# Attention and two expert mixtures on one core: the places of the second batch's attention steps and of three kinds of operand splits inside the first job

**Profiler page.** One profiled execution on the slowest core, in us unless ns is written; L12 is line 12 of the kernel. 1 busy time (PEld: TensorE's weight loads), 2 busy tenths in 40 slices (PEclk: granted clock), 3 DMA queues, 4 the chain that ended last, 5 costly groups with the idle time before them and its releaser, 6 DMA issues.

```text
span 1608.4 us, 22241 instructions
## 1 busy us (share of the span) xinstructions
PE 1585.1 (99%) x9064; PEld 1434.2 (89%) x9064; DVE 902.6 (56%) x1347; ACT 680.5 (42%) x1056; POOL 655.9 (41%) x534
## 2 busy tenths in 40 slices
PE   8799999999999999999999999999999999999999
PEld 7688999899899999989989899898999989999897
DVE  6756554654555564865555555556555555554553
ACT  5635343543443453434344443444434434343341
POOL 5524335343334452333433434544343333433331
PEclk9999999999999998999999999999999999999999
DMA  9532212121212121122212213122321221212221
GB/s 173 108 84 66 86 59 66 53 92 53 66 53 92 53 66 53 53 76 69 66 58 87 66 53 92 55 64 71 113 66 54 91 66 53 92 54 65 68 77 40
DMA packets 150229, 115.54 MB, mean 72 GB/s; under 512 B 22632, under 2 KB 120936, under 8 KB 150128
## 3 DMA queue, kind: packets, MB, share of 16 engines
q1 hardware_dynamic: 150128, 114.13, 24.5%
HBM read 110.96 MB, written 3.15 MB: 71 GB/s over the span
## 4 chain that ended last, share of the span: by engine, by line
PE 95%; DVE 3%; ACT 1%; issue 1%; POOL 0%; DVEq 0%; POOLq 0%; ACTq 0%
PE banks L598 30%; PE banks L600 30%; PE banks L599 30%; PE banks L685 1%; PE banks L535 1%; PE banks L523 1%; PE banks L551 1%; DVE k_bd L991 0%; DVE banks L1054 0%; DVE s_lo L1029 0%; PE banks L677 0%; PE banks L691 0%; ACT s_hi L827 0%; PE banks L579 0%; PE banks L594 0%
## 5 line engine op out<-in xcount | busy, mean ns | idle before, releaser
L479 POOL TENSOR_TENSOR w_lo<-w_raw,w_hi 128x1024 fp32r<-128x1024 f32 x96 | 311.9, 3249 | 723.4 <-ACT w_hi L832 723.4
L598 PE MATMUL banks<-t_lo,s_hi 128*128 128x384 f32 x1344 | 455.9, 339 | 1.9 <-DVE h_lo L1058 1.1
L600 PE MATMUL banks<-t_hi,s_lo 128*128 128x384 f32 x1344 | 452.2, 336 | 0.0
L599 PE MATMUL banks<-t_hi,s_hi 128*128 128x384 f32 x1344 | 451.8, 336 | 0.0
L598 PE MATMUL banks<-w_lo,h_hi 128*128 128x512 f32 x1152 | 449.7, 390 | 0.0
L599 PE MATMUL banks<-w_hi,h_hi 128*128 128x512 f32 x1152 | 448.8, 390 | 0.0
L600 PE MATMUL banks<-w_hi,h_lo 128*128 128x512 f32 x1152 | 448.5, 389 | 0.0
L861 ACT ACTIVATE part<-banks 128x384 f32<-128x384 f32 x384 | 188.9, 492 | 597.2 <-PE banks L600 597.0
L1054 DVE TENSOR_TENSOR banks<-banks,part 128x384 f32<-128x384 f32 x384 | 206.9, 561 | 303.8 <-ACT part L861 172.2
L865 ACT ACTIVATE h_hi<-banks 128x384 fp32r<-128x384 f32 x384 | 186.4, 492 | 256.9 <-DVE banks L1054 256.9
L1076 DVE SCALAR_TENSOR_TENSOR rows<-banks,gate,rows 128x512 f32<-128x512 f32 x258 | 189.0, 748 | 172.4 <-PE banks L600 172.4
(11 more groups left out here) (102 smaller groups left out, 658.2 us busy)
## 6 DMA issues: line engine op xcount, KB each, us to landing
w_raw<-in_moe_w SPq DMA_DIRECT2D x192, 256.0 KB, 3.1
w_raw<-in_moe_w SPq DMA_DIRECT2D x48, 1024.0 KB, 5.4
q_in<-in_q SPq DMA_DIRECT2D x8, 384.0 KB, 5.5
k_in<-in_k SPq DMA_DIRECT2D x8, 384.0 KB
out_x<-rows SPq DMA_DIRECT2D x12, 256.0 KB, 2.8
v_bd<-in_v SPq DMA_DIRECT2D x16, 184.0 KB, 6.8
v_bd<-in_mem_v SPq DMA_DIRECT2D x16, 48.0 KB
v_bd<-in_v SPq DMA_DIRECT2D x32, 4.0 KB, 6.1
```

Of the source, the lines that this page charges most:

```text
L479: pool.tensor_tensor(out=w2_lo[at][:, fs, :], in0=w2_raw[:, fs, :], in1=w2_hi[at][:, fs, :].bitcast(F32), op=ALU.subtract).then_inc(w2_lo_ ...
L598: pe.matmul(out_, lhs_hi, rhs_lo, start=start, stop=False, skip_group_check=chained)
L599: pe.matmul(out_, lhs_hi, rhs_hi, start=False, stop=False, skip_group_check=chained)
L600: return pe.matmul(out_, lhs_lo, rhs_hi, start=False, stop=stop, skip_group_check=chained)
```

**Starting point.**

| | us |
|---|---|
| median of three runs | 1611.72 |
| the profiled execution, its own time | 1610.58 |
| its span | 1608.4 |
| TensorE busy | 1585.1 (99%) |
| VectorE busy | 902.6 (56%) |
| ScalarE busy | 680.5 (42%) |
| GpSimd busy | 655.9 (41%) |
| TensorE busy in 0 to 50, 50 to 100, 100 to 150 us | 41.04, 42.77, 46.86 |
| TensorE busy in 150 to 200, 200 to 250, 250 to 300 us | 50.00, 50.00, 50.00 |
| one product, start to start (126.31 to 127.35) | 1.04 |

**Reference program.**

```python
for c in range(S // 32):                      # attention, chunk of 32 queries, context -16 .. +8
    scores = scale * q_c @ concat(mem_k, k_ctx).T
    a = softmax(scores)
    out[:, :, c_start:c_end] = a @ concat(mem_v, v_ctx)
x = out as (1536, 512)
...
for e in range(4):                            # first mixture; the second has 8 experts
    h = np.maximum(x @ w1[e], 0.0)            # (1536, 512) @ (512, 1024)
    out += p[:, e:e + 1] * (h @ w2[e])        # (1536, 1024) @ (1024, 512)
...
```

**Patch.**

- The eight-places rule of the units is replaced by tables: unit 4's turned probabilities go from place 3 to 4, its attend from 5 to 7, its turned x from 7 to 11; unit 5's scores go from place 8 to 11 and its later steps from 11, 13, 15 to 15, 16, 17; unit 6's scores go from 16 to 17; unit 7's scores go from 24 to 23, its turned x from 31 to 34 (the end). Q and K of units 5 to 7 are turned at other places too.
- At one place, turned x now comes ahead of scores on TensorE; on ScalarE the exponentials come ahead of the copies and part saves of the place.
- The splits of the first projection's weights stand at places of their own: quarter 1 at place 4; quarters 2 and 3 at 14 and 18, in the second projection; quarter 4 at 28 (ScalarE) and 29 (VectorE).
- Of quarter 1's low part VectorE makes three of the seven slices and GpSimd four; a semaphore tells TensorE (third product of quarter 1) and the load of the next weights.
- GpSimd makes the first two sums of quarter 1's weights before it waits for unit 3; its sum for quarter 4 and the copy for unit 7 stand ahead of a split of the second projection's weights. SyncE issues the load of quarter 4's weights ahead of unit 7's v.

```diff
@@ -204,7 +204,7 @@
         small_loaded = sem("small_loaded")
         w1_loaded, w2_loaded = sem("w1_loaded"), sem("w2_loaded")
         s_step, s_summed = sem("s_step"), sem("s_summed")
-        s_hi_ready, s_lo_ready = sem("s_hi_ready"), sem("s_lo_ready")
+        s_hi_ready, s_lo_ready, s_lo_by_pool = sem("s_hi_ready"), sem("s_lo_ready"), sem("s_lo_by_pool")
         w2_hi_ready, w2_lo_ready = sem("w2_hi_ready"), sem("w2_lo_ready")
         t_summed, t_hi_ready, t_lo_ready = sem("t_summed"), sem("t_hi_ready"), sem("t_lo_ready")
         t_early_summed, t_early_hi, t_early_lo = sem("t_early_summed"), sem("t_early_hi"), sem("t_early_lo")
@@ -247,15 +247,16 @@
         EARLY = [(q, i) for q in (0, 1) for i in range(PRODUCTS)] + [(-1, t) for t in range(ST)] + [
             (q, i) for q in (2, 3) for i in range(PRODUCTS)]
         LATER = 4
-        W2_SPLIT = {5: (0, 0), 8: (0, 1), 23: (1, 0), 26: (1, 1)}
-        UNIT_AT = {u: 8 * (u - PAIRS) - 3 for u in range(PAIRS, UNITS)}
-        TURN_Q = {at - 4: u for u, at in UNIT_AT.items() if u > PAIRS}
-        TURN_K = {at - 1: u for u, at in UNIT_AT.items() if u > PAIRS}
-        SCORES = {at + 3: u for u, at in UNIT_AT.items()}
-        EXPS = {at + 4: u for u, at in UNIT_AT.items()}
-        TURN_PROBS = {at + 6: u for u, at in UNIT_AT.items()}
-        ATTEND = {at + 8: u for u, at in UNIT_AT.items()}
-        TURN_X = {at + 10: u for u, at in UNIT_AT.items()}
+        W2_SPLIT = {5: (0, 0), 8: (0, 1), 23: (1, 0), 30: (1, 1)}
+        SPLIT_S_HI = {4: 1, 14: 2, 18: 3, 28: 4}
+        SPLIT_S_LO = {4: 1, 14: 2, 18: 3, 29: 4}
+        TURN_Q = {1: 5, 12: 6, 18: 7}
+        TURN_K = {6: 5, 16: 6, 21: 7}
+        SCORES = {0: 4, 11: 5, 17: 6, 23: 7}
+        EXPS = {1: 4, 13: 5, 18: 6, 25: 7}
+        TURN_PROBS = {4: 4, 15: 5, 19: 6, 27: 7}
+        ATTEND = {7: 4, 16: 5, 20: 6, 29: 7}
+        TURN_X = {11: 4, 17: 5, 23: 6, 34: 7}
 
         block = ctx.enter_context(nc.Block())
 
@@ -311,6 +312,8 @@
                 src = weights(n)[0].rearrange("(c p) f -> p c f", p=P)
                 if quad:
                     sp.wait_ge(s_lo_ready, quad)
+                if quad == 2:
+                    sp.wait_ge(s_lo_by_pool, 1)
                 for odd in (1, 0):
                     f = 2 * j + odd
                     at = 0 if odd else 2
@@ -351,8 +354,8 @@
             load_w2(1)
             load_qk(7)
             load_v(6)
+            load_w1(4)
             load_v(7)
-            load_w1(4)
             load_w1(5)
             load_w2(2)
             for quad in range(LATER, ALLQ):
@@ -397,15 +400,22 @@
                 made[0] += 1
                 pool.wait_ge(v_ones, 2 * made[0])
 
-            def sum_s(quad):
-                a21, a22, a11, a12, s1, s2, s3, s4 = [w1_raw[:, i, :, :] for i in range(8)]
+            a21, a22, a11, a12, s1, s2, s3, s4 = [w1_raw[:, i, :, :] for i in range(8)]
+
+            def sum_s_of_raw(quad):
                 pool.wait_ge(w1_loaded, 32 * (quad + 1))
                 pool.tensor_tensor(out=s1, in0=a21, in1=a22, op=ALU.add).then_inc(s_step, 1)
                 pool.tensor_tensor(out=s3, in0=a11, in1=a21, op=ALU.subtract)
+
+            def sum_s_of_sums(quad):
                 pool.wait_ge(s_step, 2 * quad + 1)
                 pool.tensor_tensor(out=s2, in0=s1, in1=a11, op=ALU.subtract).then_inc(s_step, 1)
                 pool.wait_ge(s_step, 2 * quad + 2)
                 pool.tensor_tensor(out=s4, in0=a12, in1=s2, op=ALU.subtract).then_inc(s_summed, 1)
+
+            def sum_s(quad):
+                sum_s_of_raw(quad)
+                sum_s_of_sums(quad)
 
             def may_sum(p):
 
@@ -468,6 +478,7 @@
             sum_t2(0, 0, t_early_summed)
             sum_t3(0, 0, t_early_summed)
             sum_t4(0, 0, t_early_summed)
+            sum_s_of_raw(1)
             pool.wait_ge(x_taken, PAIRS)
             sum_t2(0, 1)
             sum_t3(0, 1)
@@ -479,7 +490,10 @@
                 pool.tensor_tensor(out=w2_lo[at][:, fs, :], in0=w2_raw[:, fs, :],
                                    in1=w2_hi[at][:, fs, :].bitcast(F32), op=ALU.subtract).then_inc(w2_lo_ready, 1)
 
-            sum_s(1)
+            sum_s_of_sums(1)
+            pool.wait_ge(s_hi_ready, 2)
+            pool.tensor_tensor(out=s_lo[1][:, 3:PRODUCTS], in0=w1_raw[:, 4:PRODUCTS + 1, :, :],
+                               in1=s_hi[1][:, 3:PRODUCTS].bitcast(F32), op=ALU.subtract).then_inc(s_lo_by_pool, 1)
             split_w2(0, 0)
             sum_s(2)
             split_w2(0, 1)
@@ -488,10 +502,10 @@
             sum_s(3)
             pool.wait_ge(s_summed, 4)
             share_v(6)
+            sum_s(4)
+            pool.wait_ge(s_summed, 5)
+            share_v(7)
             split_w2(1, 0)
-            pool.wait_ge(w2_lo_ready, 3)
-            share_v(7)
-            sum_s(4)
             split_w2(1, 1)
             for quad in range(LATER, ALLQ):
                 if quad + 1 < ALLQ:
@@ -615,6 +629,8 @@
                     pe.wait_ge(t_lo_ready, PRODUCTS * p + t_place(p, i) + 1)
                 if i == 2:
                     pe.wait_ge(part_copied, 4 * quad + 1)
+                    if quad == 1:
+                        pe.wait_ge(s_lo_by_pool, 1)
                 if i == 3 and quad:
                     pe.wait_ge(h_lo_ready, 4 * (quad - 1) + 4)
                 if i == 4:
@@ -720,14 +736,14 @@
                     turn_q(TURN_Q[place])
                 if place in TURN_K:
                     turn_k(TURN_K[place])
+                if place in TURN_X:
+                    turn_x(TURN_X[place])
                 if place in SCORES:
                     scores(SCORES[place])
                 if place in TURN_PROBS:
                     turn_probs(TURN_PROBS[place])
                 if place in ATTEND:
                     attend(ATTEND[place])
-                if place in TURN_X:
-                    turn_x(TURN_X[place])
 
             for place, (quad, i) in enumerate(EARLY):
                 beside(place)
@@ -908,27 +924,27 @@
                     copy_q(TURN_Q[place])
                 if place in TURN_K:
                     copy_k(TURN_K[place])
+                if place in TURN_X:
+                    take_x(TURN_X[place])
+                if place in EXPS:
+                    exps(EXPS[place])
                 if place in TURN_PROBS:
                     copy_probs(TURN_PROBS[place])
-                if place in TURN_X:
-                    take_x(TURN_X[place])
 
             split_t_late(1)
             split_t_late(2)
             for place, (quad, i) in enumerate(EARLY):
                 beside(place)
+                if place in SPLIT_S_HI:
+                    split_s(SPLIT_S_HI[place])
                 if i == 0 and quad > 0:
                     keep_part(quad, 0)
                 if i == 1 and quad >= 0:
                     hidden(quad, 0)
                 if i == 2 and quad >= 0:
                     keep_part(quad, 1)
-                    if quad > 0:
-                        split_s(quad + 1)
                 if i == 3 and quad >= 0:
                     keep_part(quad, 2)
-                    if quad == 0:
-                        split_s(1)
                 if i == 4 and quad >= 0:
                     keep_part(quad, 3)
                 if i == 5 and quad >= 0:
@@ -938,8 +954,6 @@
                     hidden(quad, 3)
                 if place < 3:
                     split_t_late((4, 5, 6)[place])
-                if place in EXPS:
-                    exps(EXPS[place])
                 if place in W2_SPLIT:
                     split_w2(*W2_SPLIT[place])
             beside(len(EARLY))
@@ -1025,9 +1039,11 @@
                 ins.then_inc(x_scaled, 1)
 
             def split_s(quad):
+
                 dve.wait_ge(s_hi_ready, quad + 1)
-                dve.tensor_tensor(out=s_lo[quad % 2][:], in0=w1_raw[:, 1:PRODUCTS + 1, :, :],
-                                  in1=s_hi[quad % 2][:].bitcast(F32), op=ALU.subtract).then_inc(s_lo_ready, 1)
+                n = 3 if quad == 1 else PRODUCTS
+                dve.tensor_tensor(out=s_lo[quad % 2][:, 0:n], in0=w1_raw[:, 1:n + 1, :, :],
+                                  in1=s_hi[quad % 2][:, 0:n].bitcast(F32), op=ALU.subtract).then_inc(s_lo_ready, 1)
 
             def split_t(p, i):
                 dve.wait_ge(t_hi_ready, PRODUCTS * p + t_place(p, i) + 1)
@@ -1161,16 +1177,14 @@
             split_t_late(2)
             for place, (quad, i) in enumerate(EARLY):
                 beside(place)
+                if place in SPLIT_S_LO:
+                    split_s(SPLIT_S_LO[place])
                 if i == 1 and quad >= 0:
                     add(quad, 0)
                     hidden(quad, 0)
                 if place in (1, 2, 3):
                     split_t_late((4, 5, 6)[place - 1])
-                if i == 3 and quad > 0:
-                    split_s(quad + 1)
                 if i == 4 and quad >= 0:
-                    if quad == 0:
-                        split_s(1)
```

**Effect.** Run time went down by 0.63%.

The changed kernel took 1602.5 us (median of five runs, 1601.97 to 1604.22) beside 1611.72 us before: a ratio of 0.9937 with a 95% interval of 0.9923 to 0.9952. The forecast was 1604.1 us. In the profiled executions the span went from 1608.4 to 1600.8 us.

What follows compares the result with a forecast made beforehand. TensorE was taken to set the end: 8.6 us of its first-job waits go, less 0.5 us kept and 0.5 us for new ones, so 7.6 us off 1611.7 gives 1604.1 us, range 1601.5 to 1608.0.

Steps and rivals of the forecast that it cites:

- TensorE is the path and only its waits can go: Whole kernel: TensorE, on 95% of the chain of waits, sets the end; its first-job work stays, all later jobs only shift.
- The sum, 8.6 us of waits less 1.0: TensorE's waits in the first job's 34 places: 1.96, 0.95, 2.58, 2.06 and 1.08 us go, less 1.0 us kept or new.
- 0.5 us had been set aside: Fourth place: about 0.5 us of wait kept, since the next product comes just behind VectorE's shift, add and split.
- the splits can go where their engines idle: First-projection weight splits move into the second projection or to the end, where ScalarE and VectorE are mostly idle.
- the splits in front caused the waits: Two of three waits for probabilities follow a split: ScalarE's 1.71 us before exponentials, VectorE's 2.02 us before a row maximum.
- two ways to the same gain: Guess before the splits-alone run: new places and moved splits remove the same waits, so their gains add to more than the whole.
- four places more: Unit 4's turned x gets four places more, as part of removing TensorE's waits; its wait was 0.95 us.
- two places earlier: Quarter 4's split, behind which the wait at 136.13 us stood, was said to be now two places earlier.
- The strongest way to the other side, a late v: Unit 6's v waits for an attend three places later; if units 6 and 7 each stall TensorE 6 us, 1616 us.

**Why the prediction was right, and where its reasons were not.**

**The main cause.** The kernel got faster (1611.72 to 1602.5 us, ratio 0.9937, 0.9923 to 0.9952) because TensorE hardly waits any more inside the first job: from unit 4's scores to quarter 4's first product its waits went from 8.81 to 0.80 us and the stretch from 83.46 to 75.00 us, and the rest of the program is as long as before within 0.43 us (1472.27 and 1472.70 us). Neither half of the change does this: with the new places of the steps alone the stretch took 80.39 us, with the splits moved alone 93.32 us.

Wait by wait, in us. The fourth column is a kernel with the steps at their old places, the splits moved, and the loads of q and k for units 6 and 7 issued ahead of two weight loads, an order that the change itself does not have.

| TensorE waits for | before | new places alone | splits moved, q and k loads ahead | changed |
|---|---|---|---|---|
| unit 4's probabilities | 1.96 | 0 | 2.66 | 0.24 |
| unit 4's turned x | 0.95 | 0 | 1.15 | 0 |
| unit 5's probabilities | 2.58 | 0 | 1.24 | 0 |
| unit 7's probabilities | 2.06 | 0 | 0.91 | 0 |
| quarter 4's first product | 1.08 | 1.12 | 0.70 | 0 |
| anything else | 0.18 | 5.16 | 0 | 0.56 |

So the new places take away four of the five waits, the moved splits, with GpSimd's new order, keep others from coming in their stead, and the fifth wait goes only with both.

**That TensorE is the path and only its waits can go: right.** In all seven kernels profiled, what follows the first job is 1471.97 to 1472.80 us long, though that job varies by 18 us.

**The sum, 8.6 us of waits less 1.0: right in size.** All five waits counted went (one to 0.24 us), and one new wait came, 0.56 us, at the product where 0.5 us had been set aside, behind a shift, an add and a split on VectorE. The span fell by 7.6 us, the very sum, but that it met to a tenth is luck: the stretch shrank by 8.46 us, it began 0.43 us later, and what follows it was 0.43 us longer, two terms that the sum did not have and that are of the size of the scatter between runs. Of the 8.46 us, 8.01 are waits (8.81 less 0.80; the five of the sum and one of 0.18 us for a turning of q). The other 0.45 lie in gaps that the timeline gives no wait for, and what made them is not shown; the largest is at unit 4's turned x, where before the next product began 1.02 us after that step's start, beside 0.57 or 0.58 us at the other three units.

**That the splits can go where their engines idle: incomplete.** The prediction looked at the engines that do the splits and not at what waits for them. The raw weights' buffer is free only when the split is done, the next weights' load waits for that in SyncE's program, and q and k of the later units stand behind that load. With the splits moved and the steps at their old places TensorE waited 2.25 and 6.87 us for q, and the kernel took 1620.43 us beside 1612.6. The longer wait stood behind quarter 2's split in the second projection, the shorter behind GpSimd's new share of quarter 1's low part. Putting the q and k loads of units 6 and 7 ahead of those weights took both waits away and gave 1610.42 us. In the changed kernel the same danger is met with no room to spare:

```profile
82.13 2.03 DVE L1045 TENSOR_TENSOR s_lo<-w_raw,s_hi 128x1792 fp32r<-128x1792 f32 x1 [1.03 <-ACT s_hi L843]
...
85.71 0.50 SPq L272 DMA_DIRECT2D q_in<-in_q  x1
```

Here the second projection begins at 79.21 us, since attention steps that stood ahead of it have gone behind it and no q is waited for; so quarter 2's split ends at 84.16 us and not at 94.89, and unit 7's q is issued at 85.71 us and not at 96.44. It takes 10.8 us to land, at 96.5 us. TensorE's last matmul ahead of the turning started at 96.10 us and the turning at 96.61, 0.51 us later, where 0.32 us stand with nothing to wait for: some 0.2 us of wait. The table had put that turning one tile later; without that tile of 2.7 us the wait would be about 3 us (an estimate).

**That the splits in front caused the waits, and so moving them or moving the steps takes them away: half right.** I had expected two ways to the same gain, whose parts would add to more than the whole. The opposite holds: the ratio is 0.9969 with the places alone, 1.0045 with the splits alone, and 0.9937 with both. Even with the q loads put right the parts add to less: 0.9983 with the splits. With the steps moved and the splits left, the splits stand in front of other things that TensorE needs (1.49 us behind a split of 1.70 us on ScalarE, 1.07 and 1.12 us behind splits of about 2 us on VectorE, 1.25 us behind one of 3.59 us on GpSimd).

**Two distances were misread.** Unit 4's turned x was given "four places more". It stands four places later, but its attend moved by two as well, so the chain between them gained two; the wait went all the same, with the new places alone too. And quarter 4's split was said to be two places earlier. It is one place earlier on both engines (29 to 28 on ScalarE, 30 to 29 on VectorE). With all splits moved and the steps at their old places the wait ahead of quarter 4 went only from 1.08 to 0.70 us.

**The strongest way to the other side, a late v: it did not come.** GpSimd's copy for unit 6 ended at 102.73 us and its attend began at 104.47 us. The danger was in the same queue one load earlier, at q.

**Two parts that the sum did not price.** Putting ScalarE's exponentials back behind the copies cost 1.72 us of the stretch, in one execution. Giving all of quarter 1's low part to VectorE cost 0.86 us there, too little for the timed runs to show (1602.21 beside 1602.5 us). On this the trace also shows VectorE and GpSimd in each other's way: VectorE's three slices started at 63.91 us and took 0.96 us, and GpSimd's four, started at 63.96 us, took 3.17 us, where its next subtraction of the same size took 2.39. The difference, 0.78 us, is near the 0.91 us that VectorE had left. The Trainium skill, "SBUF — State Buffer", section "SBUF: two separate sides", says that VectorE with two inputs in SBUF and GpSimd lock one port pair in turn, the later one standing still; by that rule GpSimd waits out what is left of VectorE's instruction, and the trace agrees.

**The timed gain is larger than the traced one, and why is in part open.** The medians differ by 9.2 us and the ratio means 10.2 us (7.7 to 12.4), the two traces 7.6. By the ratios, the times of all four other timed kernels differ from their traces to the same side, by 1.9 to 3.9 us, so most of the difference lies with the trace that all are compared with: the profiled execution of the kernel before took 1610.58 us, where its medians in the later rounds were 1612.6 and 1612.71. Its executions scatter more, 1608.37 to 1617.99 us there, beside 1601.97 to 1604.22 us for the five of the changed kernel, and time goes with the mean granted clock of each: 0.996 in the two fastest (1608.37 and 1608.58 us), 0.988 to 0.990 in the three slowest (1617.35 to 1617.99 us), and 0.994 or 0.995 in all five of the changed kernel. So the scatter goes with the clock. That the waits bring the clock down is not shown. For it speaks that after the same wait of 2.66 us, in two kernels with the splits moved, the granted clock fell to 0.50 in one (the six turned tiles took 1.54 us) and stayed at 1.00 in the other (0.87 us). The Trainium skill, "TensorE: Matmul & The Clock Gate", section "What's actually happening", describes the lower rate as the idle state and the monitor that sets it as not in step with the kernel; that fits the two traces, where one wait had both outcomes. But in the traces of both the kernel before and the changed one the clock also fell twice outside the first job with TensorE busy throughout (0.74 from 620 to 640 us before, where 48 matmuls of 8 columns had started at 618.83 us), which is no idle state; there the measurement decides.

**Not tested alone** are the two sums that GpSimd makes early, the new order of its sum and copy for unit 7, the later split of the second projection's weights (place 26 to 30) and the load of quarter 4's weights ahead of unit 7's v.

**What to carry to other kernels.**

When a long operation is moved to a place where its own engine idles, follow its output: which buffer does it free, which load waits for that buffer, and what stands behind that load in the issuing queue. Give loads that wait for nothing late a place ahead of loads that do. Two moves that each look like half of a gain can need each other, so that one alone costs time.

**What the runs showed of the hardware.**

- Unit 7's q, 384 KB, was issued right behind 1.5 MB of weights in six kernels. In five of them k of the same unit followed within 1.4 us and q took 10.1 to 11.2 us to land; in the sixth, with the new places of the steps alone, k followed 8.9 us later and q landed in 6.3 us. Issued 16 us ahead of the weights it took 3.3 us. So the weights in front are one part of the 10 to 11 us, and what is issued behind seems to be another.
- After 6.87 us of wait TensorE ran at a granted clock of 0.50 for some 6 us (107 to 113 us), with second-projection matmuls 0.43 us apart instead of 0.23; a wait of 2.66 us was followed by the lower level in one of two kernels.
- The clock fell to 0.50 with TensorE busy throughout, too: before, 48 matmuls of 8 columns started at 618.83 us, and from 622 to 632 us the granted clock was 0.50.
- A subtraction on VectorE and one on GpSimd that started 0.05 us apart took 0.96 and 3.17 us; GpSimd's took 2.39 us beside VectorE's adds and copies out of PSUM. In the changed kernel it also went the other way: a subtraction on VectorE, started at 101.36 us beside a copy on GpSimd that ran until 102.73 us, took 3.25 us instead of 2.03.
